# Feed-forward layers: turning the input rows inside the second layer's row tiles instead of between blocks

## The edit

Block 0 is turned row tile by row tile as its gathers land, into three banks. Block 1 is turned inside up(0), one column tile after every fourth hidden tile (`TURNS` is 3, 7, 11). Blocks 2 to 5 are turned inside down(n - 2), one column tile after each of its first three row tiles. The first layer waits for each column tile of its input by itself in its first hidden tile. VectorE's scaling of block 1 comes after the casts of block 0, that of block 2 between up(0) and up(1), and those of later blocks after the casts in the second layer's time.

```diff
+        xg_first = sems("xg_first", BT)
...
+        turn_of = lambda t: bank[7] if t == 2 else bank[t % 2]
+        TURNS = [KFF // 4 * (kd + 1) - 1 for kd in range(KD)]
...
-            def transpose_block(n):
+            def turn_first():
+
+                for a in range(BT):
+                    pe.wait_ge(xg_scaled, a + 1)
+                    for kd in range(KD):
+                        m = pe.transpose(turn_of(kd)[:, a * P:(a + 1) * P], xg[:, 0, a, kd * P:(kd + 1) * P], ident[:])
+                        if a == BT - 1:
+                            m.then_inc(xt_mm, 1)
+
+            def turn(n, kd):
+                t = n * KD + kd
                 pe.wait_ge(xg_scaled, BT * (n + 1))
-                for kd in range(KD):
-                    t = n * KD + kd
-                    if t >= 2:
-                        pe.wait_ge(xT_lo, t - 1)
-                    for a in range(BT):
-                        m = pe.transpose(bank[t % 2][:, a * P:(a + 1) * P], xg[:, n % 2, a, kd * P:(kd + 1) * P], ident[:])
-                    m.then_inc(xt_mm, 1)
+                pe.wait_ge(xT_lo, t - 1)
+                for a in range(BT):
+                    m = pe.transpose(turn_of(t)[:, a * P:(a + 1) * P], xg[:, n % 2, a, kd * P:(kd + 1) * P], ident[:])
+                m.then_inc(xt_mm, 1)
 
             def up(n):
-                pe.wait_ge(xT_lo, (n + 1) * KD)
...
                     for kd in range(KD):
+                        if fi == 0:
+                            pe.wait_ge(xT_lo, n * KD + kd + 1)
...
                     m.then_inc(up_mm, 1)
+                    if n == 0 and fi in TURNS:
+                        turn(1, TURNS.index(fi))
 
             def down(n):
...
                     m.then_inc(down_mm, 1)
+                    if n + 2 < NB and a < KD:
+                        turn(n + 2, a)
 
             pe.wait_ge(y_hi, SLOTS)
             pe.wait_ge(f_lo, NFP)
-            transpose_block(0)
+            turn_first()
             up(0)
             for n in range(NB):
                 if n + 1 < NB:
-                    transpose_block(n + 1)
                     up(n + 1)
                 down(n)
...
             def up(n):
...
                     act.copy(gT[:, n % 2, 0, fi], g32[:, t % 2]).then_inc(g_hi, 1)
+                    if n == 0 and fi in TURNS:
+                        cast_x(1, TURNS.index(fi))
...
                     act.mul(o_sb[:, t % 2], bank[5 + t % 3][:, 0:DM], 1.0 / (SFX * SFW * SFW)).then_inc(o_done, 1)
+                    if n + 2 < NB and a < KD:
+                        cast_x(n + 2, a)
...
-            cast_block(0)
+            for kd in range(KD):
+                cast_x(0, kd)
             up(0)
             for n in range(NB):
                 if n + 1 < NB:
-                    cast_block(n + 1)
                     up(n + 1)
                 down(n)
...
             def scale_block(n):
-                dve.wait_ge(xg_load[n % 2], 16 * BT * (n // 2 + 1))
+                if n:
+                    dve.wait_ge(xg_load[n % 2], 16 * BT * ((n + n % 2) // 2))
                 for a in range(BT):
+                    if n == 0:
+                        dve.wait_ge(xg_first[a], 16)
...
             dve.wait_ge(gate_ready, 1)
             scale_block(0)
+            for kd in range(KD):
+                cast_low(0, kd)
             scale_block(1)
-            cast_block(0)
             up(0)
-            for n in range(NB):
-                if n + 1 < NB:
-                    cast_block(n + 1)
-                    if n + 2 < NB:
-                        scale_block(n + 2)
-                    up(n + 1)
+            scale_block(2)
+            for n in range(NB - 1):
+                up(n + 1)
+                if n + 2 < NB:
+                    for kd in range(KD):
+                        cast_low(n + 2, kd)
+                if n + 3 < NB:
+                    scale_block(n + 3)
```

More of the change, by code:

```diff
@@ L666, in _, with cast_x @@
                     load_piece(j // 3)
[L669 to L675, removed]
+            def cast_x(n, kd):
+                t = n * KD + kd
+                act.wait_ge(xt_mm, t + 1)
+                if n >= 2 and kd == 0:
+                    act.wait_ge(up_mm, (n - 1) * KFF)
+                act.mul(xT[:, n % 2, 0, kd], turn_of(t)[:], SFX).then_inc(xT_hi, 1)
             def up(n):
@@ L960, in scale_block, with cast_low @@
             def scale_block(n):
-                dve.wait_ge(xg_load[n % 2], 16 * BT * (n // 2 + 1))
+                if n:
+                    dve.wait_ge(xg_load[n % 2], 16 * BT * ((n + n % 2) // 2))
                 for a in range(BT):
+                    if n == 0:
+                        dve.wait_ge(xg_first[a], 16)
                     dve.tensor_scalar(xg[:, n % 2, a, :], xg[:, n % 2, a, :], gate[:, n * BT + a:n * BT + a + 1], None, ALU.mult).then_inc(xg_scaled, 1)
[L965 to L970, removed]
+            def cast_low(n, kd):
+                t = n * KD + kd
+                dve.wait_ge(xT_hi, t + 1)
+                dve.scalar_tensor_tensor(out=xT[:, n % 2, 1, kd], in0=turn_of(t)[:], scalar=SFX, in1=xT[:, n % 2, 0, kd],
+                                         op0=ALU.mult, op1=ALU.subtract).then_inc(xT_lo, 1)
             def up(n):
@@ L980, in up @@
                     dve.tensor_tensor(gT[:, n % 2, 1, fi], g32[:, t % 2], gT[:, n % 2, 0, fi], ALU.subtract).then_inc(g_lo, 1)
+                    if n == 0 and fi in TURNS:
+                        cast_low(1, TURNS.index(fi))
             dve.wait_ge(gate_ready, 1)
             scale_block(0)
+            for kd in range(KD):
+                cast_low(0, kd)
             scale_block(1)
-            cast_block(0)
             up(0)
-            for n in range(NB):
-                if n + 1 < NB:
-                    cast_block(n + 1)
-                    if n + 2 < NB:
-                        scale_block(n + 2)
-                    up(n + 1)
+            scale_block(2)
[6 more added lines that the diff above has]
+                    scale_block(n + 3)
         @block.gpsimd
@@ L1045, in _ @@
                     pool.indirect_dma_start(out=xg[:, n % 2, a, :], out_offset=None, in_=ys_dram,
-                                            in_offset=bass.IndirectOffsetOnAxis(ap=pos_i[:, i:i + 1], axis=0)).then_inc(xg_load[n % 2], 16)
+                                            in_offset=bass.IndirectOffsetOnAxis(ap=pos_i[:, i:i + 1], axis=0)).then_inc(xg_load[n % 2] if n else xg_first[a], 16)
 def kernel(**inputs):
```

## What the kernel has to compute

```python
def _moe2_ref(x, w_in, w_out) -> np.ndarray:      # x (3072, 384), w_in (384, 2048), w_out (2048, 384)
    h = x @ w_in
    g = h * (1.0 / (1.0 + np.exp(-h)))
    return (g @ w_out).astype(np.float32)

def reference(**kwargs):
    ...
    attn_out = _attn_ref(**attn_kwargs)
    B, H, S, D = attn_out.shape
    x = np.ascontiguousarray(attn_out.transpose(0, 2, 1, 3)).reshape(B * S, H * D)
    x = _moe_ref(x=x, **moe_kwargs)
    return _moe2_ref(x=x, **moe2_kwargs)
```

## The kernel as it stood

| what | value |
|---|---|
| time, median of 3 runs | 1115.98 us (1114.36 to 1116.2) |
| profiled execution: its own time / its span | 1113.62 us / 1111.9 us |
| busy over the whole span | PE 917.9 us (83%), DVE 489.6 (44%), ACT 319.1 (29%), POOL 61.7 (6%) |
| L517, matmuls of the first layer (864) | 197.7 us busy |
| L530, matmuls of the second layer (768 + 384) | 126.3 + 63.7 us busy |
| L683 sigmoid, L687 high half (ACT), one | 592 ns, 618 ns |
| L978 product, L980 low half (DVE), one | 684 ns, 692 ns |
| L675 high half of `xT` (ACT), L969 low half (DVE), one | 597 ns (median), 687 ns |

### Profiler output for the unedited kernel

The page is one execution under the profiler, slowest core; times in us unless marked ns, Lnnn a source line. Parts: engine busy times, 40 slices in busy tenths (PEclk is TensorE's granted clock), DMA queues, the critical chain, the costliest instruction groups (busy, mean ns, idle before and its releaser), DMA issues.

```text
span 1111.9 us, 32672 instructions
## 1 busy us (share of the span) xinstructions
PE 917.9 (83%) x14557; PEld 651.3 (59%) x14557; DVE 489.6 (44%) x999; ACT 319.1 (29%) x560; POOL 61.7 (6%) x76
## 2 busy tenths in 40 slices
PE   4377678777676439999999995889999999999998
PEld 4367667666566337777777784334645455454564
DVE  4997768687863243222223221556062351513400
ACT  1213232323333103222233221445052341513400
POOL 1000000000000011111111102110010100000000
PEclk9998655675665559999999998889999999999999
DMA  9677978786678464868878622110010100000000
GB/s 246 157 192 212 251 205 251 203 232 180 198 209 254 128 262 142 305 225 307 320 267 305 233 74 68 33 29 1 22 36 15 43 1 30 1 15 15 7 23 29
DMA packets 107980, 159.13 MB, mean 143 GB/s; under 512 B 35440, under 2 KB 94832, under 8 KB 103360
## 3 DMA queue, kind: packets, MB, share of 16 engines
q1 hardware_dynamic: 98848, 133.84, 38.3%
q0 software_dynamic: 3520, 10.82, 3.5%
q10 hardware_dynamic: 5472, 12.39, 3.1%
HBM read 163.49 MB, written 40.70 MB: 184 GB/s over the span
## 4 chain that ended last, share of the span: by engine, by line
PE 65%; DVE 11%; DMA 8%; issue 7%; SPq 6%; ACT 4%; POOL 1%; ACTq 0%; DVEq 0%
PE bank L517 15%; PE s_bank L530 11%; PE s_bank L494 10%; PE bank L483 7%; PE bank L530 6%; DMA W<-w_parts 3%; DMA x_homes<-x_rows 3%; PE bank L364 2%; SPq L258 2%; PE bank L401 2%; PE bank L397 2%; SPq L265 2%; PE bank L352 2%; PE bank L375 2%; PE bank L420 2%
## 5 line engine op out<-in xcount | busy, mean ns | idle before, releaser
L517 PE MATMUL bank<-xT,WI 128*128 128x512 f16 x864 | 197.7, 394 | 8.5 <-DVE xT L969 8.5
L517 PEld LDWEIGHTS bank<-xT,WI 128*128 128x128 f16 x864 | 86.6, 101 | 118.2 <-issue 13.4
L494 PE MATMUL s_bank<-W,hT 128*128 128x384 f16 x744 | 126.0, 326 | 10.7 <-DVE hT L954 9.4
L483 PE MATMUL bank<-xsT,W 128*128 128x128 f16 x2232 | 131.6, 221 | 1.1 <-issue 0.6
L483 PEld LDWEIGHTS bank<-xsT,W 128*128 128x128 f16 x2232 | 128.9, 99 | 2.4 <-issue 1.0
L530 PE MATMUL s_bank<-WO,gT 128*128 128x384 f16 x768 | 126.3, 327 | 0.0
L530 PEld LDWEIGHTS s_bank<-WO,gT 128*128 128x128 f16 x768 | 75.1, 98 | 50.0
L494 PEld LDWEIGHTS s_bank<-W,hT 128*128 128x128 f16 x744 | 71.1, 98 | 56.5 <-issue 10.5
L980 DVE TENSOR_TENSOR gT<-g,gT 128x512 f16<-128x512 f32 x96 | 66.4, 692 | 65.7 <-ACT gT L687 65.7
L687 ACT CAST gT<-g 128x512 f16<-128x512 f32 x96 | 59.3, 618 | 81.2 <-DVE g L978 81.2
L978 DVE TENSOR_TENSOR g<-bank,sig 128x512 f32<-128x512 f32 x96 | 65.7, 684 | 21.6 <-ACT sig L683 21.5
(11 more groups left out here) (126 smaller groups left out, 887.2 us busy)
## 6 DMA issues: line engine op xcount, KB each, us to landing
W<-w_parts SPq DMA_DIRECT2D x62, 1536.0 KB
stage<-in_w SPq DMA_DIRECT2D x128, 192.0 KB, 3.6
w_parts<-parts SPq DMA_DIRECT2D x128, 192.0 KB, 2.9
KQ<-in_kq SPq DMA_DIRECT2D x48, 192.0 KB, 5.3
KV<-in_kv SPq DMA_DIRECT2D x24, 384.0 KB, 5.8
y_sorted<-ys ACTq DMA_DIRECT2D x31, 192.0 KB, 4.1
x_rows<-Y_sb SPq DMA_DIRECT2D x96, 48.0 KB, 2.8
x_homes<-x_rows SPq DMA_DIRECT2D x24, 192.0 KB, 4.4
```

Source lines behind the costliest of these rows:

```text
L483: m = pe.matmul(b[:, f_ * P:(f_ + 1) * P], w1h(j % NW, pw)[:, kd, fi * P:(fi + 1) * P], xsT[:, j % 2, px, kd * P:(kd + 1) * P], start=(kd ...
L494: m = pe.matmul(b[:, 0:DM], hT[:, j % 2, ph, fi * P:(fi + 1) * P], w2h(j % NW, pw)[:, fi, :], start=(fi == 0 and t == 0), stop=(fi == KF - ...
L517: m = pe.matmul(bank[2 + t % 3][:], wi(pw)[:, kd, fi * P:(fi + 1) * P], xT[:, n % 2, px, kd], start=(kd == 0 and i == 0), stop=(kd == KD - ...
```

## Forecast, written ahead of the run

TensorE was taken to bound the feed-forward. Start with blocks 0 and 1 (13 us), joints (7.7) and clock (5.1) sum to 25.8 us, from 1115.98 to 1090 us; range 1084 to 1098 us.

## On the chip

Faster: a run takes 2.5% less time than it did.

| | before | after |
|---|---|---|
| time, median (4 runs each) | 1116.09 us | 1089.95 us (1087.32 to 1091.66) |
| ratio of the times, 95% interval | | 0.9745 (0.9718 to 0.9773) |
| profiled execution: its own time / its span | 1113.62 / 1111.9 us | 1090.45 / 1088.7 us |
| first gather of the feed-forward issued at | 684.10 us | 692.19 us |
| from there to the end of the span | 427.8 us | 396.5 us |

The page of after, part 1: busy time in us, share of the span and instructions of each engine. TensorE does the same 14557 matmuls.

What follows compares the result with a forecast made beforehand.

Steps and rivals of the forecast that it cites:

- An earlier start: Start of the feed-forward: casting block 0 without waiting for block 1's rows starts the first layer near 693.1, 7.5 us earlier.
- The first layer of blocks 0 and 1: Without a joint, paced by the VectorE-ScalarE loop, these blocks end near 761 instead of 774.25: 13 us including the start.
- Four joints: Joints ahead of blocks 2 to 5: casts hidden behind second-layer row tiles, 3.92 us becomes 2.0, 1.9 us each, together 7.7.
- The clock: First layer of blocks 3 to 5: the idle joint lowers the granted clock; without it 1.7 us each, 5.1 us.
- A loss by stalls: Transposes among second-layer matmuls stall TensorE 3 us each, clock still falls; 15 stalls eat the gain, 1118 us; slower 0.03.

## Looking back

### Why the prediction was right

The main cause: TensorE bounds the feed-forward, and in the kernel before it stood idle at the start and at every joint between blocks, while ScalarE and VectorE cast what it had just turned. After most joints it also ran its first matmuls at half clock (a granted clock of 0.50, 1.2 GHz, between 877 and 879 us). The change hides the casts behind matmuls, those of block 1 behind the first layer of block 0 and those of later blocks behind the second layer; after its first hidden tile TensorE hardly waits any more. From the first gather to the end of the span that is 427.8 us before and 396.5 after, 31.3 us less. The median times, 1116.09 and 1089.95 us, are 26.1 us apart; the ratio of the times is given as 0.9745 (0.9718 to 0.9773), which is 25 to 31 us. With one part at a time put back, the stretch from the first gather to the end grew again by 17.1 us (the joints of blocks 2 to 5), 6.6 us (the joint of block 1) and 5.6 us (the order at the start), together 29.3 of the 31.3 us.

Point by point:

- *An earlier start, 7.5 us.* Right: 7.1 us (16.54 to 9.40 us from the first gather). With only VectorE's scaling of block 1 put back ahead of the casts of block 0, 4.6 us of it went away in the trace. The other 2.5 us, the difference to the kernel before, belong to turning row tile by row tile and to waiting for each column tile by itself; these two were not separated.
- *The first layer of blocks 0 and 1, some 5.5 us on top of the start, since a loop of VectorE and ScalarE would pace them.* Too small: 7.9 us (73.61 us before, 65.68 after). In the kernel before, the joint of block 1 lasted 6.1 us (733.92 to 740.03), 4.8 more than its transposes cost after the change, and the block behind it took 34.22 us instead of 31.08, with a granted clock of 0.50 in its first five microseconds; the prediction had no term of its own for that fall. The loop runs as forecast, at 1.98 us a hidden tile with the casts and the scaling on top. But the forecast let TensorE end with the loop, while TensorE works up to three banks ahead of it: it ended these blocks at 767.27 us, VectorE's last product at 771.03. Only in the last 13 tiles, with that lead used up, does the loop pace TensorE, and there it costs little: the last 180 matmuls took 39.31 us, which is 1.966 us a hidden tile against 1.943 in the later blocks, 0.45 us in all. With block 1 alone turned between the blocks again, the two blocks took 6.6 us more.
- *Four joints, 1.9 us each, 7.7 us together, with 2.0 us left for the transposes.* Mis-sized: the transposes between second-layer matmuls cost 0.44 us for four, 1.3 us for a block, so each joint gave 2.6 us (3.92 - 1.3) and all four 10.4. I had allowed 0.67 us for four, what a group takes when TensorE starts on it from a wait.
- *The clock, 1.7 us in three blocks, 5.1 us.* Right, and shown by itself: with the joints filled by matmuls whose results nobody reads, each joint as long as before and the same transposes in it, the first-layer blocks behind them took 31.25 us instead of 32.94, and the kernel 0.9939 of its time (0.9912 to 0.9966). In the kernel after, the four blocks behind these joints took 31.08 us each, 5.8 us less together. Of that 5.1 us are the clock; the other 0.17 us a block also went where the clock had been full before (31.25 to 31.08), so it isn't the clock's.
- *A loss by stalls, 3 us at each of fifteen inserted groups of transposes:* did not occur. (Fifteen such stalls are 45 us and would have given some 1135 us, not the 1118 stated.) The 48 matmuls of a row tile take 7.80 us with and without transposes between row tiles, and no wait of TensorE for casts is left after the first hidden tile.

The terms measured in the trace add up to 31.2 us (7.1 + 7.9 + 10.4 + 5.8), more than the 25.8 us forecast; the time came out at 1089.95 us against 1090 all the same. Part of that agreement is luck: the mechanism was right, but two terms were taken too small by 5.1 us together. In the profiled executions the first gather was issued at 684.10 us before and 692.19 after, and over the four other kernels that ran here, with the same code ahead of it, between 682.83 and 692.03 us. The kernel before and the one with filled joints have 684.10 and 690.18, the kernel after and the three with a part put back 682.83 to 692.19, so nothing shows that the change itself delays it. How much of the 2.8 us between the ratio's 28.5 us and the trace's 31.3 us is this spread isn't settled.

With the joints put back for blocks 2 to 5, and the first two blocks left as they are after the change, the kernel took 17.1 us more from the first gather to the end (413.6 us): four joints of 4.07 us and three first-layer blocks of 32.9 us. The timed ratios put it at some 12 us, with some five microseconds of uncertainty either way.

The Trainium skill, in the page "TensorE: Matmul & The Clock Gate", section "Why this matters for your kernels", warns that a long enough idle gap between bursts of matmuls brings TensorE back to the lower clock. In direction the trace agrees: 0.60 in the four microseconds around the end of a joint, 1.00 with the joint filled or gone. But the page speaks of one unbroken gap, and these joints have two waits (0.97 and 1.41 us) with transposes between them; how such a joint comes to count as a gap isn't shown here.

### What to carry to other kernels

When a bounding engine waits at a boundary for others to prepare its input, price the wait twice: the idle time itself, and the slower clock in the matmuls behind it (here 2.6 us a joint beyond the transposes, and 1.7 us in three blocks of four). Feeding the preparation into a stretch that has no use for those engines costs only the bounding engine's own part (0.44 us for four fp32 transposes), provided the buffers allow preparing two blocks ahead. In an in-order engine, look for an operation on later data that waits ahead of work on data that is already there; one such line held up the first layer by 4.6 us. Ask also how far the bounding engine can run ahead of the loop that feeds it: three banks of lead left 0.45 us of the loop's pace to be seen.

### What the runs showed of the hardware that was not expected

Of four joints with the same 3.92 us, three lowered the clock (32.94 us for the block behind) and that of block 2 did not (31.25 us). With the joints put back it was again block 2 that kept the clock (31.24 us, the others 32.90 to 32.93). The joint of block 1 cost the block behind it different amounts: 34.22, 32.65 and 32.54 us in three kernels. What decides it was not tried. The Trainium skill, page "TensorE: Matmul & The Clock Gate", section "Part 1: The HAM clock gate", says that the activity window runs freely and isn't reset when a kernel starts; that would fit, but no run here moved a joint against it.

Ahead of the feed-forward, equal code took between 682.83 and 692.19 us in six profiled executions, 9.4 us, which is more than most of the terms above. Comparing traces from an event behind that part made effects of 5 us readable, though each kernel has only one trace here.
